# A recurrent mixer ahead of experts and a feed-forward net: the causal triangle masked in halves, squares taken in two places, the turns written out

**Trace summary.** The page is one execution under the profiler, slowest core; times in us unless marked ns, Lnnn a source line. Parts: engine busy times, 40 slices in busy tenths (PEclk is TensorE's granted clock), DMA queues, the critical chain, the costliest instruction groups (busy, mean ns, idle before and its releaser), DMA issues.

```text
span 795.4 us, 17722 instructions
## 1 busy us (share of the span) xinstructions
PE 733.4 (92%) x6922; PEld 678.7 (85%) x6922; DVE 441.6 (56%) x1056; ACT 368.0 (46%) x838; POOL 149.1 (19%) x159
## 2 busy tenths in 40 slices
PE   4887888887799999999899999989999999999998
PEld 4766766676788799999779999987899998879998
DVE  5888888886567643136675212667622246764221
ACT  4667767775356532125664112457512235662210
POOL 4567566764101100000011000001100000110000
PEclk9999999999899999999999999999999999999999
DMA  6665857675100010000001000000100000000000
GB/s 168 173 149 115 228 120 184 149 144 112 53 1 1 17 45 21 21 11 11 1 2 60 21 16 7 21 1 1 62 11 11 21 21 1 2 2 1 21 21 21
DMA packets 102193, 40.63 MB, mean 51 GB/s; under 512 B 86000, under 2 KB 101488, under 8 KB 102128
## 3 DMA queue, kind: packets, MB, share of 16 engines
q1 hardware_dynamic: 101856, 38.55, 19.0%
q0 software_dynamic: 272, 1.18, 0.5%
HBM read 30.19 MB, written 9.54 MB: 50 GB/s over the span
## 4 chain that ended last, share of the span: by engine, by line
PE 69%; DVE 11%; ACT 9%; issue 7%; POOL 1%; ACTq 0%; DVEq 0%; DMA 0%; SPq 0%; POOLq 0%
PE sc_ps L1459 20%; PE tp L1581 19%; PE sc_ps L1596 5%; PE tp L1488 4%; PE mx_ps L1502 3%; PE tp L1459 3%; PE mx_ps L1459 3%; DVE grow L1009 3%; DVE suf L991 2%; PE sc_ps L1471 2%; PE mx_ps L1596 2%; ACT pr L878 1%; DVE carry L1046 1%; ACT scrap L772 1%; PE sc_ps L1473 1%
## 5 line engine op out<-in xcount | busy, mean ns | idle before, releaser
L966 ACT ACTIVATE hT_hi<-sc_ps 128x256 fp32r<-128x256 f32 x144 | 54.8, 384 | 192.5 <-PE sc_ps L1459 192.5
L1459 PE MATMUL sc_ps<-aT_hi,w_hi 128*128 128x256 f32 x432 | 123.1, 285 | 0.0
L1459 PE MATMUL sc_ps<-aT_hi,w_lo 128*128 128x256 f32 x432 | 122.2, 283 | 0.0
L1459 PE MATMUL sc_ps<-aT_lo,w_hi 128*128 128x256 f32 x432 | 122.2, 283 | 0.0
L1301 DVE SCALAR_TENSOR_TENSOR hT_lo<-sc_ps,hT_hi 128x256 fp32r<-128x256 f32 x144 | 60.7, 424 | 72.0 <-ACT hT_hi L966 71.4
L1581 PE MATMUL tp<-w_hi,hT_hi 128*128 128x384 f32 x288 | 97.2, 338 | 0.0
L1581 PE MATMUL tp<-w_hi,hT_lo 128*128 128x384 f32 x288 | 96.8, 336 | 0.0
L1581 PE MATMUL tp<-w_lo,hT_hi 128*128 128x384 f32 x288 | 96.7, 336 | 0.0
L757 POOL TENSOR_TENSOR spread<-coef,gate 128x256 f32<-128x256 f32 x24 | 14.2, 612 | 367.0 <-issue 325.6
L1459 PEld LDWEIGHTS sc_ps<-aT_lo,w_hi 128*128 128x128 f32 x432 | 82.3, 190 | 0.0
L1459 PEld LDWEIGHTS sc_ps<-aT_hi,w_lo 128*128 128x128 f32 x432 | 82.3, 190 | 0.0
(11 more groups left out here) (185 smaller groups left out, 1707.9 us busy)
## 6 DMA issues: line engine op xcount, KB each, us to landing
nat_w<-in_w SPq DMA_DIRECT2D x16, 288.0 KB, 3.3
nat_k<-in_k SPq DMA_DIRECT2D x16, 288.0 KB, 3.8
nat_r<-in_r SPq DMA_DIRECT2D x16, 288.0 KB, 4.1
vc<-in_v SPq DMA_DIRECT2D x32, 144.0 KB, 2.9
stage<-in_moe_w_ch SPq DMA_DIRECT2D x6, 768.0 KB, 5.7
x_scratch<-ystage SPq DMA_DIRECT2D x16, 288.0 KB, 4.2
out<-ost SPq DMA_DIRECT2D x24, 192.0 KB, 1.9
xs<-x_scratch SPq DMA_DIRECT2D x3, 1152.0 KB, 5.6
```

Source lines behind the costliest of these rows:

```text
L966: nc.scalar.activation(hT_hi[:, n % FT, :], sc_ps[:, n % 4 // 2, n % 2, 0:TF], ACT.Relu).then_inc(h_hi, 1)
L1459: last = pe.matmul(o, a, c, start=(i == 0), stop=(i == len(ops) - 1), skip_group_check=True)
```

**Old kernel.**

- time before, median of 3: 797.95 us (797.62 to 798.23)
- the profiled execution: 796.91 us
- its span in the trace: 795.4 us
- TensorE / VectorE / ScalarE / GpSimd busy: 92% / 56% / 46% / 19% of the span
- DMA: 40.63 MB, 51 GB/s mean
- chain that ended last: TensorE 69%, VectorE 11%, ScalarE 9%, issue 7%, GpSimd 1%

**Task.**

```python
def _attn_ref(r, k, v, w, u):            # B 4, H 8, S 768, D 48
    for t in range(S):
        cur = einsum('bhd,bhe->bhde', u * k[t], v[t])
        y[:, :, t] = einsum('bhd,bhde->bhe', r[t], state + cur)
        state = w[t][..., None] * state + einsum('bhd,bhe->bhde', k[t], v[t])

x = y.transpose(0, 2, 1, 3).reshape(B, S, H * D)
# then 4 causal softmax attention experts, top 2 per token, weighted by a gate:
x = sum(gate[e] * softmax(causal(q_e k_e^T * scale)) v_e wo_e)
# then layer norm and a feed-forward net, 384 -> 1536 -> 384, with a residual:
out = x + relu(norm(x) @ w_ch1) @ w_ch2
```

**Change tried.** The triangle is masked in two calls per unit, each for three chunks, each behind its own copy by ScalarE; the outputs of three chunks wait for their own half. `at` is laid out with the chunk ahead of the head. The first half is masked in the turn of the pairs themselves, the second at the head of the next turn, ahead of the diagonal. The two squares of a unit are parted: that of the suffix products (`suf`) now comes behind the keys, that of the growth behind the second `early`; the scans that write `suf` and `grow` each wait for the square of their own tensor. The hardware loop is written out. In the last unit the second half of the pairs comes ahead of `key_values` and of the second outputs of the unit before, VectorE carries the states ahead of the last `y_half`, and ScalarE's second `early` comes ahead of the states. The loads of the expert weights are issued at the end of their turn, behind a store of `ystage`.

```diff
         khn = sb("khn", [P, NC, P], on=p1)
-        at = sb("at", [P, 2, 2, NC, C], on=p1)
+        at = sb("at", [P, 2, NC, 2, C], on=p1)
         carry = sb("carry", [P, NC - 1, PW], on=p1)
...
             turn(0, 0, 0)
-            with eng.Fori(0, B - 1) as b:
+            for b in range(B - 1):
                 for i in range(1, HP + 1):
                     turn(b * HP + i, b, i)
             for i in range(1, HP):
                 turn((B - 1) * HP + i, B - 1, i)
+        def inner(un):
+            return 0 < un <= (B - 1) * HP
+
         def exists(un):
...
                     sp.dma_start(dst, src).then_inc(stage_in[n % 2], 16)
             def turn(un, b, i):
-                if isinstance(un, int) and i == 1:
-                    load_expert(0)
-                    load_expert(1)
                 load_sums(un, i)
-                if not isinstance(un, int) and i == 1:
+                if inner(un) and i == 1:
...
                 if exists(un + 1):
                     store_sums(un + 1, i + 1)
+                if not inner(un) and i == 1:
+                    load_expert(0)
+                    load_expert(1)
...
                 par = i % 2
                 pool.wait_ge(adiag_in[par], (b * (HP // 2) + i // 2 + 1) * 16)
                 pool.wait_ge(y_out, un * G)
-                pool.wait_ge(early_ok, un * G + G)
                 pool.tensor_tensor(vdiag[:, :, :].rearrange("p c (h d) -> p c h d", h=2),
                                    vc[:, par, :, :, :],
                                    adiag[:, par, :, :].rearrange("p h c -> p c h").unsqueeze(3)
                                    .to_broadcast([P, NC, 2, D]),
                                    ALU.mult).then_inc(vdiag_ok, 1)
-            def triangles(un, i):
-
-                x = at[0:HALF, i % 2, :, :, 0:HALF].rearrange("p h c t -> p (h c) t")
+            def triangles(un, i, g):
+
+                pool.wait_ge(early_ok, un * G + g + 1)
+                x = at[0:HALF, i % 2, g * GC:(g + 1) * GC, :, 0:HALF].rearrange("p c h t -> p (c h) t")
                 pool.affine_select(out=x, in_=x, compare_op=ALU.is_gt, fill=0.0, base=0,
-                                   pattern=[[0, 2 * NC], [1, HALF]], channel_multiplier=-1).then_inc(tri_ok, 1)
+                                   pattern=[[0, GC * 2], [1, HALF]], channel_multiplier=-1).then_inc(tri_ok, 1)
             def low(piece, n):
...
             def turn(un, b, i):
                 if i >= 1:
+                    triangles(un - 1, i - 1, 1)
                     diagonal(un - 1, b, i - 1)
-                    triangles(un - 1, i - 1)
                 if exists(un + 1):
                     diagonal_sums(un + 1, b, i + 1)
+                    triangles(un, i, 0)
                     keys(un + 1, i + 1)
-                if not isinstance(un, int) and i >= 2:
+                if inner(un) and i >= 2:
                     low(ffn_piece(b, 1, i - 2), b * (2 * CUTS) + (i - 2) * 2 + 1)
...
             with pool.If(rows >= P):
                 first_x()
+            for g in range(G):
+                triangles(NU - 1, HP - 1, g)
             diagonal(NU - 1, B - 1, HP - 1)
-            triangles(NU - 1, HP - 1)
...
         @block.scalar
         def _(act):
-            def unit_squares(un):
+            def back_squares(un):
                 act.wait_ge(sq_ok, un * 2)
                 act.wait_ge(suf_ok, un + 1)
                 nc.scalar.activation(scrap[:, :], suf[:, :], ACT.Square,
                                      accum_out=column(squares, 0, un)).then_inc(sq_ok, 1)
+
+            def growth_squares(un):
                 act.wait_ge(grow_ok, un + 1)
                 act.wait_ge(sq_ok, un * 2 + 1)
                 nc.scalar.activation(scrap[:, :], grow[:, :], ACT.Square,
                                      accum_out=column(squares, 1, un)).then_inc(sq_ok, 1)
             def column(x, j, un):
-                return x[:, j, un:un + 1] if isinstance(un, int) else x[:, j, bass.ds(un, 1)]
+                return x[:, j, un:un + 1]
...
                 act.wait_ge(at_ok, un * G + g + 1)
                 if i >= 2:
                     act.wait_ge(y_full, (un - 1) * G)
-                nc.scalar.activation(at[0:HALF, i % 2, :, g * GC:(g + 1) * GC, 0:HALF],
+                nc.scalar.activation(at[0:HALF, i % 2, g * GC:(g + 1) * GC, :, 0:HALF].rearrange("p c h t -> p h c t"),
                                      a_ps[0:HALF, :, 0:GC * C].rearrange("p h (c t) -> p h c t", t=C)[:, :, :, 0:HALF],
...
                 for c in range(1, NC):
                     act.wait_ge(carry_ok, un * (NC - 1) + c)
+                    if un == NU - 1:
+                        act.wait_ge(y_full, un * G - (c < GC))
                     nc.scalar.activation(state[:, c - 1, :], carry[:, c - 1, :], ACT.Copy,
                                          scale=whole[:, i % HP, c:c + 1]).then_inc(state_ok, 1)
                 if i >= 1:
                     states(un - 1, i - 1)
                 if i == 0:
-                    unit_squares(0)
+                    back_squares(0)
+                    growth_squares(0)
                 early(un, i, 0)
                 if exists(un + 2):
                     padded(b, 0, i + 2)
                 if exists(un + 1):
                     keys_out(un + 1)
+                    back_squares(un + 1)
                     early(un, i, 1)
+                    growth_squares(un + 1)
                 for j in range(1, PREP):
                     if exists(un + 2):
                         padded(b, j, i + 2)
-                if not isinstance(un, int) and i >= 2:
+                if inner(un) and i >= 2:
                     for j in range(2):
                         high(ffn_piece(b, j, i - 2), j, b + 1)
-                if isinstance(un, int) and i == HP - 2:
+                if not inner(un) and i == HP - 2:
                     high(expert_piece(0), 0, landed(0))
-                if exists(un + 1):
-                    unit_squares(un + 1)
-                if isinstance(un, int) and i == HP - 1:
-                    high(expert_piece(1), 1, landed(1))
             turns(act, turn)
+            early(NU - 1, HP - 1, 1)
             states(NU - 1, HP - 1)
-            early(NU - 1, HP - 1, 1)
+            high(expert_piece(1), 1, landed(1))
             def p_out(b, rd):
...
                 par = i % HP
                 dve.wait_ge(w_full, un + 1)
-                dve.wait_ge(sq_ok, un * 2)
+                if un:
+                    dve.wait_ge(sq_ok, un * 2 - 1)
                 dve.wait_ge(khat_ok, un)
                 for c in range(NC):
                     first, last = c * C, c * C + C - 1
                 par = i % HP
                 dve.wait_ge(whole_ok, un * 2 + 1)
                 dve.wait_ge(qhat_ok, un)
+                dve.wait_ge(sq_ok, un * 2)
                 dve.reciprocal(by_chunk(grow[:, :])[:, :, 0:1], whole[:, par, :].unsqueeze(2)).then_inc(whole_ok, 1)
                 dve.wait_ge(whole_ok, un * 2 + 2)
...
                 if i >= 1:
                     stage_free(b, i - 1)
                     y_half(un - 1, i - 1, 0)
+                masked(un, i, 1)
                 if exists(un + 1):
-                    masked(un, i, 1)
                     queries(un + 1, i + 1)
+                else:
+                    for c in range(NC):
+                        carried(un, i, c)
                 if i >= 1:
                     y_half(un - 1, i - 1, 1)
                 if exists(un + 1):
                     sums(un + 1)
-                if not isinstance(un, int) and i >= 2:
+                if inner(un) and i >= 2:
                     low(ffn_piece(b, 0, i - 2), b * (2 * CUTS) + (i - 2) * 2)
                     outs(b, m)
             turns(dve, turn)
-            masked(NU - 1, HP - 1, 1)
-            for c in range(NC):
-                carried(NU - 1, HP - 1, c)
             stage_free(B - 1, HP - 1)
             y_half(NU - 1, HP - 1, 0)
...
             def outputs(un, i, g):
                 pe.wait_ge(at_ok, un * G + g + 1)
-                pe.wait_ge(tri_ok, un + 1)
+                pe.wait_ge(tri_ok, un * G + g + 1)
...
             def turn(un, b, i):
                 keys_back(un, i)
                 pairs(un, i, 0)
-                if isinstance(un, int) and un == NU - 1:
+                if un == NU - 1:
                     pe.wait_ge(flags_ok, 2)
                     pe.wait_ge(khn_ok, un + 1)
                     pe.matmul(tp1[0:1, 0:1], row_ok[:, :], ones[:, 0:1], start=True, stop=True).then_inc(rows_full, 1)
                     outputs(un - 1, i - 1, 0)
+                    pairs(un, i, 1)
                     key_values(un, b, i)
                     outputs(un - 1, i - 1, 1)
-                    pairs(un, i, 1)
                     return
                 if i >= 1:
                     outputs(un - 1, i - 1, 0)
```

More of the change, by code:

```diff
@@ L335, in r_bank @@
         def r_bank(un):
-            if isinstance(un, int) and un == 0:
+            if un == 0:
```

(14 more changed lines are left out.)

**Predicted.** The prediction took VectorE to bound the repeated turns, busy 9.66 of 11.72 us. From 797.95 us it took 13 for the turns and 3 for the last unit, about 782 us, between 776 and 790.

**After the run.** Change in run time: -2.2%.

The changed kernel takes 780.49 us (779.97 to 781.55, 4 runs) against 797.98 us for the kernel before beside it: ratio 0.9783, 95% interval 0.9766 to 0.98, so 17.5 us or 2.2% faster. The profiled execution has a span of 779.4 us against 795.4.

The account below looks back on a forecast made before the run.

Parts of the forecast that it names:

- That the wait for the square is what VectorE idles on: Repeated turns: VectorE's scan of the decays waits for the growth's square, 18.5 us in 13 turns; the change removes this wait.
- 13 forecast: Repeated turns: with pieces 11.72 to about 10.6 us, without 10.59 to about 9.8; 9 x 1.1 + 4 x 0.8.
- That pieces come later and take something back: Repeated turns: ScalarE makes weight pieces one square later and VectorE reads them, so not all 18.5 us come back.
- That shares the same slack; I count nothing more for it: Repeated turns: triangles in halves take GpSimd's 0.86 us away from the first outputs, counted as no further gain.
- Writing the turns out at zero: Repeated turns: writing out the hardware loop gains 0 us; first-passage turns (11.71 us) ran no slower than third-passage ones (11.72).
- Three microseconds from the last unit: Last unit: pairs a stage earlier and triangle ahead of the diagonal let outputs start near 199 instead of 202.29, 3 us.
- nothing changes behind them: Last unit: behind the start of the last outputs nothing changes, so no gain or loss was counted there.

**Why the prediction was right, and where its account was not.**

**The measured outcome.** The kernel went from 797.98 to 780.49 us, inside the forecast of 776 to 790 and 1.5 us from the forecast 782. The main cause is a pair of edits that pay only together: VectorE's scans no longer wait for a square that ScalarE took last in its turn, and GpSimd's mask of the triangle no longer stands behind its multiply for the diagonal, in front of TensorE's outputs. The pair, with the turns written out and nothing else changed, measured 780.49 us (ratio 0.9781), as much as the whole change. In its trace 13.8 us came in the repeated turns and 4.8 us in the last unit, whose only edit is the triangle, in halves and ahead of the diagonal. The squares parted alone made the kernel slower, 803.11 us (1.0039); the triangle in halves with written turns gave 0.3% (0.9966), in its trace in the last unit only; the whole change with the triangle put back in one call behind the diagonal, in all units but the last, measured 797.67 us (0.9977). Whether the pair would also pay inside the hardware loop was not run.

**That the wait for the square is what VectorE idles on: right.** It was 18.5 us over 13 turns, and in the changed kernel no such wait is left there. Turns with weight pieces came to 10.81 us where 10.6 was forecast, those without to 9.34 where 9.8 was. Up to the last turn this gave 14.55 us, against 13 forecast, and that the two lie so near is in part luck: the nine turns with pieces gave 7.9 us where 9.9 was counted, and six turns without pieces, the first ones among them, gave 6.7 where four turns with 3.2 were counted.

**That pieces come later and take something back: right, and now with a size.** VectorE waits 0.8 us for its weight piece in nine turns, 7.2 us in all against 1.3 before. Turns with pieces got 0.9 us shorter, those without 1.25.

**"That shares the same slack; I count nothing more for it", of the triangle: the step that failed.** I credited the gain of the turns to the squares alone and counted nothing for taking GpSimd's mask of the triangle away from TensorE's first outputs. The runs show that without it there is no gain: with only the squares parted, and the mask left behind the multiply for the diagonal, the kernel took 803.11 us, and in the long turn that was looked at TensorE stood still 2.4 us waiting for GpSimd. In the 6.6 us behind it its granted clock was 0.60 and then 0.50, so pairs and transposes took up to twice their time (six transposes of the keys 1.54 us instead of 0.88) and over the recurrence VectorE's two main waits for TensorE came to 19.8 us, from 2.9, in place of the 18.5 us for the square. The sum came out right because both edits were in the change. The half clock does not make every turn long: in the kernel before, where VectorE still had its own wait, a turn at a mean granted clock of 0.85 (the third number from the right) took 11.72 us, as one at 1.00 did:

```profile
137.29:149.01 11.72, 10.47 (x160) 8.97 (x160) 10.39 (x27) 8.73 (x19) 7.71 (x6) 0.85 0.63 127
```

How much of a long turn is the standing still and how much the half clock behind it was not separated by a run. In the turn looked at, which was 3.0 us too long, the transposes and pairs at half clock were 2.3 us longer than at the full one. The Trainium skill (TensorE: Matmul & The Clock Gate, What's actually happening) says that the gate knows only a full and a half rate and gives the half one to an idle engine; the rows agree on both: after 2.5 us with 0.07 us of work the granted clock was 0.60 in the next stretch and then 0.50, which is 1.2 of 2.4 GHz.

**Of the triangle's edit the order counts more than the halves.** With one call ahead of the diagonal and everything else as changed the kernel took 783.02 us (0.9795, its interval holds the change's ratio of 0.9783); with the same call behind it, 797.67 us.

**Writing the turns out at zero: right.** Alone it measured 0.9989 (0.9971 to 1.0006).

**Three microseconds from the last unit: too small for what the edits gave, and nothing for what the loads took.** The forecast was that with the pairs a stage earlier and the triangle ahead of the diagonal the last outputs start 3 us sooner, and that nothing changes behind them. They started 6.4 us sooner beyond what the turns gave. Of these, 5.5 us also came in the kernel whose last unit kept its old order of pairs and states, so most of it is the triangle's; the new order adds about 1 us there. What reaches the experts is read from the last reciprocal to the turned x, one execution of each kernel: 24.9 us before; 20.1 with the triangle in halves ahead of the diagonal; 16.9 with the new order as well; and 22.9 in the changed kernel, whose expert loads were also moved. So the moved loads, which I had left at nothing, took back 6.0 of 8.0 us, and 2.0 us were left, where 3 were forecast. The ten expert loads hold the queue of SyncE for 7 us and now begin 9 us later than at the head of their turn (165.49 against 156.06), and the sums for the diagonal of the following units are late behind them. The last 6 KB load for the diagonal goes out 1.3 us behind the 1152 KB load of x, lands 6.8 us later, and holds up the last outputs by 6 us. With the expert loads back at the head of their turn and all else as changed the kernel took 776.58 us (0.9728), about 4 us better than the change.

**What to carry to other kernels.**

When a wait is taken off the engine that bounds a turn, look at what the other engines do last before they release it: here TensorE's wait for GpSimd (12.2 us before) cost the turns nothing while VectorE waited for the square (with it shortened and the squares as before, turns with pieces stayed at 11.74 to 11.93 us), and had to be shortened together with it. A short producer that others wait for belongs ahead of a long one that is needed later. And issue small loads that gate compute ahead of the large load that will share the DMA engines with them. What made the small load late here was a series of ten issues on the same queue, begun 14 us earlier.

**What the runs showed of the hardware that I had not expected.**

- After a standstill of TensorE of about 2.5 us (0.07 us busy) the granted clock was 0.60 and 0.50 over the next 6.6 us, although TensorE was busy without a gap from their start; with the longest wait at 0.9 us three turns in a row show 1.00.
- A lower granted clock can cost a turn nothing and still go with a longer kernel. A turn at a mean of 0.85 took the 11.72 us of a turn at 1.00 where VectorE had a wait of its own. But of 25 executions of the kernel before on one chip, the four with a mean granted clock of 0.981 or more took 796.2 to 798.1 us and the four with 0.962 or less 800.5 to 801.9 us; which of them caused the other no run shows.
- A 6 KB load of 1552 packets landed in 2.6 us (median before), in 4.1 us when issued 0.04 us ahead of a 1152 KB load of 272 packets on another queue, and in 6.8, 6.8 and 7.5 us, in three kernels, when issued 1.3, 1.7 and 1.1 us behind it: each time 0.4 to 1.1 us after that load itself.
